# Low parts of two MLP weights formed by GpSimd, the high part of w_in by ScalarE at another place of its queue

**Trace summary.** How to read it: one execution, slowest core, us unless ns; L and a number is a source line. 1 busy time by engine, 2 the same in 40 slices (tenths; PEclk the granted TensorE clock), 3 DMA queues, 4 the chain that set the end, 5 groups by cost and what they waited for, 6 DMA issues and landing times. The chain is left out here.

```text
span 441.6 us, 13097 instructions
## 1 busy us (share of the span) xinstructions
PE 382.5 (87%) x5539; PEld 364.1 (82%) x5540; DVE 290.7 (66%) x537; ACT 230.5 (52%) x433; POOL 67.7 (15%) x76
## 2 busy tenths in 40 slices
PE   3387848999999999999999943799999998999991
PEld 3386838889989889999889933699999998999991
DVE  5999797588959478931246357696596774647650
ACT  2438342377733366633345732386596594548640
POOL 3100200000020000010000032705144243210201
PEclk9999997999999999999999975599999999999998
DMA  7995000590110270110000159336728738080000
GB/s 154 328 247 138 3 3 4 111 317 4 39 39 5 53 165 1 38 39 5 3 1 0 37 198 386 100 107 226 271 84 304 254 118 309 25 304 20 27 2 25
DMA packets 22692, 49.62 MB, mean 112 GB/s; under 512 B 3892, under 2 KB 16240, under 8 KB 22160
## 3 DMA queue, kind: packets, MB, share of 16 engines
q1 hardware_dynamic: 19376, 43.72, 31.5%
q0 software_dynamic: 3136, 4.73, 3.4%
q10 hardware_dynamic: 128, 0.39, 0.3%
HBM read 44.30 MB, written 9.44 MB: 122 GB/s over the span
## 5 line engine op out<-in xcount | busy, mean ns | idle before, releaser
L1385 PE MATMUL PS<-xTh,w1h 128*128 128x224 f32 (+1 forms) x192 | 55.6, 290 | 4.1 <-DVE xTl L1293 1.8
L1386 PE MATMUL PS<-xTl,w1h 128*128 128x224 f32 (+1 forms) x192 | 55.3, 288 | 0.0
L1387 PE MATMUL PS<-xTh,w1l 128*128 128x224 f32 (+1 forms) x192 | 55.3, 288 | 0.0
L991 PE MATMUL PS<-w_in_h,mlpT 128*128 128x512 f32 x144 | 47.4, 400 | 0.0
L1385 PE MATMUL PS<-w2h,hTh 128*128 128x384 f32 x136 | 46.1, 339 | 0.0
L1387 PE MATMUL PS<-w2h,hTl 128*128 128x384 f32 x136 | 45.5, 335 | 0.0
L1386 PE MATMUL PS<-w2l,hTh 128*128 128x384 f32 x136 | 45.5, 334 | 0.0
L1385 PEld LDWEIGHTS PS<-xTh,w1h 128*128 128x128 f32 x192 | 37.9, 198 | 5.1 <-issue 2.1
L1299 DVE SCALAR_TENSOR_TENSOR hTl<-PS,hTh 128x384 fp32r<-128x384 f32 x64 | 35.3, 551 | 8.5 <-ACT hTh L1159 8.5
L1328 POOL DMA_INDIRECT out<-yo,oiu x24 | 24.0, 1000 | 99.1 <-ACT yo L1170 87.0
L1159 ACT ACTIVATE hTh<-PS 128x384 fp32r<-128x384 f32 x64 | 31.9, 499 | 13.5 <-PE PS L1387 10.9
(11 more groups left out here) (184 smaller groups left out, 884.5 us busy)
## 6 DMA issues: line engine op xcount, KB each, us to landing
w1r<-w SPq DMA_DIRECT2D x8, 1536.0 KB, 6.5
w2r<-w SPq DMA_DIRECT2D x8, 1536.0 KB, 10.6
KP<-kv SPq DMA_DIRECT2D x3, 1536.0 KB, 13.0
QT<-qt SPq DMA_DIRECT2D x6, 384.0 KB, 6.5
out<-zero SPq DMA_DIRECT2D x12, 192.0 KB, 2.7
x<-rowst SPq DMA_DIRECT2D x12, 192.0 KB, 1.9
XE<-w_out_t SPq DMA_DIRECT2D x1, 1536.0 KB, 6.4
QG<-w_out SPq DMA_DIRECT2D x1, 1536.0 KB, 11.5
```

The lines of the kernel that those rows point to most:

```text
L991: last = pe.matmul(PS[:, h_bank(n) + s, :], mlpT[:, n, x, c, :], w[:, c, o], start=(c == 0 and j == 0), stop=(c == KD - 1 and j == 2))
L1385: pe.matmul(out_ap, lhs[0], rhs[0], start=first, stop=False)
L1386: pe.matmul(out_ap, lhs[0], rhs[1], start=False, stop=False)
L1387: return pe.matmul(out_ap, lhs[1], rhs[0], start=False, stop=final)
```

**Timings so far.**

- time, median of 3 runs: 445.49 us (445.36 to 447.24)
- profiled execution: time / span: 443.64 us / 441.6 us
- PE (TensorE matmul) busy: 382.5 us, 87%
- DVE (VectorE) busy: 290.7 us, 66%
- ACT (ScalarE) busy: 230.5 us, 52%
- POOL (GpSimd) busy: 67.7 us, 15%

**Reference program.**

```python
# attention, per token t
y[:, :, t] = np.einsum('bhd,bhde->bhe', q[:, :, t], state)
v_old = np.einsum('bhde,bhd->bhe', state, kt)
state = state + bt[:, :, :, None] * np.einsum('bhd,bhe->bhde', kt, vt - v_old)
# first MLP, x: 1536 x 384, w_in: 384 x 1024, w_out: 1024 x 384
h = x @ w_in
solu = h * softmax(h)
ln = (solu - mu) / np.sqrt(var + 1e-06) * g_ln
x = ln @ w_out
# routed MLP: argmax expert of 8, capacity 384
out[i] = gate_w[i] * (relu(disp[e] @ w1[e]) @ w2[e])[pos[i]]
```

**Change tried.** GpSimd forms `w_out_l` and then `w_in_l`, behind its `strictly_lower(1)`; VectorE no longer does either. ScalarE forms `w_in_h` behind `lower_block(0)`, the last copy that joins the blocks of group 0's inverse, and no longer behind its first key copy. VectorE's key copies of group 0 get a wait for the first low part. GpSimd's next work (`clear_t(1)`) comes behind both subtractions.

```diff
@@ -304,11 +304,27 @@
                         pool.wait_ge(z_tt, g)
                     pool.affine_select(out=Ts, in_=As[:], compare_op=ALU.is_gt, fill=0.0, base=0, pattern=[[1, BL], [-1, BL]], channel_multiplier=0).then_inc(below, 1)
 
+                def w_out_low():
+
+                    pool.wait_ge(w_hi, 1)
+                    pool.tensor_tensor(w_out_l[:], w_raw, w_out_h[:].bitcast(F32), ALU.subtract).then_inc(w_lo, 1)
+
+                def w_in_low():
+
+                    pool.wait_ge(w_hi, 2)
+                    pool.tensor_tensor(w_in_l[:], w_in_raw, w_in_h[:].bitcast(F32), ALU.subtract).then_inc(w_lo, 1)
+
                 strictly_lower(0)
                 pool.wait_ge(consts2, 4)
                 pool.wait_ge(below, 1)
                 clear_t(0)
                 strictly_lower(1)
+                pool.wait_ge(z_tt, 1)
+                pool.wait_ge(below, 2)
+                w_out_low()
+                pool.wait_ge(w_lo, 1)
+                w_in_low()
+                pool.wait_ge(w_lo, 2)
                 for g in range(1, GROUPS):
                     pool.wait_ge(below, g + 1)
                     clear_t(g)
@@ -397,8 +413,6 @@
 
                 def attention(g):
                     keys(g, 0, 0)
-                    if g == 0:
-                        w_in_high()
                     values(g, 0)
                     state(g, 0)
                     keys(g, 1, 0)
@@ -518,6 +532,7 @@
                 roots(1)
                 cross_blocks(1)
                 lower_block(0)
+                w_in_high()
                 for g in range(GROUPS):
                     attention(g)
                     mlp(g)
@@ -622,6 +637,8 @@
                 def keys(g, t, c):
 
                     dve.wait_ge(k_solved, 4 * (TT * g + t + 1))
+                    if g == 0:
+                        dve.wait_ge(w_lo, 1)
                     dve.tensor_scalar(XK[0:R, t, c], xk_at(c)[0:R], -1.0, None, ALU.mult).then_inc(d_xk, 1)
 
                 def outputs(g, t):
@@ -644,8 +661,6 @@
                         lower(g + 1)
                         fold_steps(3)
                     keys(g, 0, 1)
-                    if g == 0:
-                        w_in_low()
                     if ahead:
                         fold_steps(2)
                         fold_steps(1)
@@ -689,11 +704,6 @@
                 last.then_inc(s_clear, 1)
                 dve.wait_ge(s_clear, 1)
 
-                def w_in_low():
-
-                    dve.wait_ge(w_hi, 2)
-                    dve.tensor_tensor(w_in_l[:], w_in_raw, w_in_h[:].bitcast(F32), ALU.subtract).then_inc(w_lo, 1)
-
                 systems(0)
                 scales(0)
                 lower(0)
@@ -707,8 +717,6 @@
                 mask_first()
                 systems(1)
                 lower_block(0)
-                dve.wait_ge(w_hi, 1)
-                dve.tensor_tensor(w_out_l[:], w_raw, w_out_h[:].bitcast(F32), ALU.subtract).then_inc(w_lo, 1)
                 for g in range(GROUPS):
                     ahead = g + 1 < GROUPS
                     attention(g)
```

**Outcome.** The edit cost 0.83% of the run time.

The kernel became slower: 449.33 us (447.15 to 450.26, 14 runs) against 445.68 us (442.45 to 449.62, 14 runs), a ratio of 1.0083 (95% interval 1.0063 to 1.0104). The profiled execution took 448.04 us, its span is 446.0 us.

A forecast was written before the change was run, and what follows sets the result against it. TensorE was taken to be held by VectorE's second key copy; removing 6.78 us from VectorE's queue lets TensorE resume 5.9 us earlier, less 1.4 us for an unpriced GpSimd operation: 4.5 us gained, 441.0 us, range 438.8 to 444.2.

The forecast's parts named there:

- What bounds the kernel there: Before the change TensorE stands 5.58 us until VectorE's second key copy ends at 66.91, behind both subtractions, scales and fold steps.
- ScalarE's move: Forming w_in_h, 2.76 us, fits into ScalarE's idle stretch from 49.40, ahead of its first key copy.
- GpSimd's price: About 1.24 ns an element for one input, twice that for two: 7.8 us for a subtraction of 3136 elements.
- The new waits for GpSimd's low parts: Key copies wait for GpSimd's first subtraction, ending near 55.3 as first key results arrive; output copies near 68 for the second, near 63.
- The step that failed: Second key copy follows first copy (0.7 us), fold and row steps (4.3 us), its own 0.7: ends near 61.0.
- The strongest way to the other side: GpSimd needs 16 us per subtraction; key copies start near 63.5, output copies near 79.5: about 450 us; slower given 0.04.

The follow-up runs named there:

- both kernels with VectorE's queue reordered: ScalarE's move alone plus VectorE's steps reordered, half of w_out_l early: 443.32 us against 444.92; the second also puts the first output copy before rows_of_t(2): 435.89 against 445.52.

**Why the prediction was wrong.**

**What bounds the kernel there: right.** The prediction had TensorE standing behind VectorE's second key copy. With `w_in_l` moved behind that copy, on VectorE, the time fell to 444.35 us against 444.92 (ratio 0.9959, 0.9929 to 0.9989), and with the VectorE queue reordered so that no copy is late it fell to 435.89 us (ratio 0.978).

**ScalarE's move: right that it is free, but it brings nothing by itself.** Forming `w_in_h` early on ScalarE, with both subtractions left on VectorE, gave 445.71 us against 445.87.

**GpSimd's price: nearly right.** The forecast was 7.8 us for 3136 elements, and the trace has 6.83 and 6.70 us. The Trainium skill, GPSIMD Engine Reference, section "Performance versus the Vector engine", gives 4497 ns for a two-input fp32 operation (an addition) on 2048 elements, 2.20 ns an element; 6.83 us over 3136 are 2.18, so the trace agrees.

**The new waits for GpSimd's low parts: right that they cost nothing.** The first subtraction ended at 54.67, before the first key results. With only `w_out_l` on GpSimd, the key copies waited for it as in the change, and the time was 445.53 us against 445.87. With only `w_in_l` on GpSimd, for which no key copy waits, it was 448.12 us.

**The step that failed** is the path of the second key copy. The prediction let it follow GpSimd's first result after the first key copy (0.7 us), the fold and row steps (4.3 us) and its own 0.7 us, so that "it ends near 61.0, and TensorE resumes 5.9 us earlier". It took VectorE's steps ahead of that copy at the lengths they had without GpSimd's work beside them: this cost stood at nothing in the path, and only 1.4 us came off the gain for an operation that it said no row priced.

In fact the main cause of the slower kernel is that VectorE stood while GpSimd subtracted. A scale step of 0.17 us lasted 2.80 us and ended 0.03 us after the first subtraction; another of 0.19 us lasted 6.50 us and ended 0.04 us after the second. VectorE left that third scale step at 61.49, where it had left it at 53.57 before: 7.92 us later. Of this it got back 3.62 us, since `w_in_l` (3.36 us and 0.26 us of waiting) no longer stood between; the second key copy ended 4.3 us later, at 71.22 and not at 66.91. (These 7.92 us include 2.31 us by which TensorE's blocks came later in this profile. They do not add to it, since VectorE would have stood until GpSimd's ends anyway: in a second profile the blocks came 0.8 us earlier and the copy ended at 71.32.)

At the first maximum of the MLP the difference was 4.0 us, and in the spans 4.4 us. The profile of before flatters this comparison, since TensorE stood 2.18 us within its small block products near 41 us in the change, and not at all there before; in the profile with ScalarE's move alone, where this gap was 1.04 us, the copy ended at 68.10, and the change's came 3.1 us after that. The medians put the loss at 3.65 and, on a second chip, at 3.75 us. The taking away of `w_out_l` from VectorE gave nothing, since VectorE then stood for the rest of the time that GpSimd needed for it.

Two runs show this hold apart from all else. A GpSimd subtraction added to the kernel before, whose result nobody reads, made VectorE's own `w_out_l` show 6.29 instead of 3.42 us and the kernel 0.36% slower (446.77 us against 445.87, ratio 1.0010 to 1.0062). The change with its subtractions cut into 14 pieces, the same work with the same waits, took 445.90 us against 444.92 (ratio 1.0015, 0.9993 to 1.0037). A third run agrees: with both key copies, which read PSUM, ahead of the scales, the change took 441.95 us where it took 449.27 on the same chip. The held steps were then off the path, but part of these 7.3 us is the better order itself.

The Trainium skill states this in SBUF — State Buffer, section "SBUF: two separate sides": VectorE and GpSimd have one pair of ports in common, an exclusive lock that the first to start keeps for its whole instruction, against VectorE instructions in a two-port mode, and against those with two SBUF inputs only when GpSimd reads SBUF too. The ends at 54.70 and 61.49 agree with it, the first of them if the one-input scale step ran in such a mode, which no run here shows by itself. Three GpSimd memsets (no input) added to the kernel before agree too: beside them VectorE's `w_out_l` with its two inputs kept 3.42 us, and the one-input scale step was held to 1.95 us. Two GpSimd multiplications by a constant in their place fit it only in part: `w_out_l` ended at 57.33, about 2 us sooner than the rule would have it (the first multiplication's end near 55.8 and 3.4 us more).

**The strongest way to the other side** was named as GpSimd needing 16 us for each subtraction. It missed the mechanism: the kernel got slower with GpSimd faster than forecast. The danger was not how late GpSimd's result is but what its running does to the engine that it was to relieve. The chance given to slower was 0.04, yet the trace of the kernel before shows the hold once, in the preparation of group 0, far ahead of the stretch where the change acts. GpSimd's and VectorE's timelines of before:

```profile
11.80 1.26 POOL L305 TENSOR_SCALAR_AFFINE_SELECT Tw<-As 128x1024 f32<-128x1024 f32 x1 [7.20 <-DVE As L541]
```

```profile
12.05 1.05 DVE L552 TENSOR_SCALAR nq<-nq 128x32 f32<-128x32 f32 x1 [0.33 <-ACT nq L333]
```

This is the same scale step that took 0.17 us at 52.93. Here it lasted 1.05 us and ended at 13.10, 0.04 us after GpSimd's select of an SBUF tile.

**What to carry to other kernels.**

Work moved from VectorE to GpSimd did not run in parallel to VectorE's work on SBUF: here 13.5 us of GpSimd subtractions held VectorE for 8.9 us (2.63 + 6.31) to relieve it of 6.8. Ask which VectorE steps will run beside it, and look in the trace for one small step that lasts longer once than elsewhere and ends with a GpSimd instruction. Steps that read PSUM, and here a transpose and a reciprocal, kept their times, so put those on the path next to GpSimd's work, or cut GpSimd's work into short instructions. Before moving work to another engine, look whether its place in the queue is at fault: with both subtractions left on VectorE but out of the way of the copies that TensorE waits for, the kernel took 435.89 us, 2.2% less than before and 3% less than the change; part of this seems to be TensorE's clock, which did not fall there.

**What the runs showed of the hardware that was not expected.**

- The hold lasted until GpSimd's instruction ended, 2.63 and 6.31 us on steps of 0.2 us, even for a step on 32 elements. The profile shows it as the step's own duration, with no idle time before it. The one exception is `w_out_l` beside GpSimd's multiplications, which ended about 2 us sooner.
- GpSimd was held by VectorE as well. In both kernels with VectorE's queue reordered, the first half of `w_out_l` began on VectorE just before GpSimd's select, which then lasted 2.74 us instead of 1.27. In the first of them, whose VectorE's and GpSimd's timelines follow, it ended 1.14 us after VectorE's end at 47.76:

```profile
45.99 1.77 DVE L715 TENSOR_TENSOR w_out_l<-QG,w_out_h 128x1568 fp32r<-128x1568 f32 x1
```

```profile
46.16 2.74 POOL L305 TENSOR_SCALAR_AFFINE_SELECT Tw<-As 128x1024 f32<-128x1024 f32 x1 [0.77 <-DVE As L540]
```

- A GpSimd memset left a VectorE subtraction of two SBUF tiles at 3.42 us, but held a VectorE scale step of one (1.95 us instead of 0.17).
- A GpSimd multiplication by a constant over 3072 elements took 8.0 and 9.3 us, more than the 6.70 us of a subtraction of two tiles; part of it may be waiting for VectorE. A subtraction with the same tile as both inputs took 5.30 us.
- TensorE's clock fell where it stood: within the idle stretches of 5.6 us (before) and 7.1 us (after) the granted clock fell from 1.00 to 0.50 (2.4 to 1.2 GHz), and it was back at 1.00 near 72 and 76 us. In the fastest kernel it never fell in that part; by the two reordered kernels' profiles that was worth 3.7 us, as much as the whole loss of the change (argued, since no run changed the clock alone). In the profile with ScalarE's move alone the clock stood at 0.50 from 28 to 56 us too, ahead of the stall. There it cost nothing that shows: TensorE's products with `TT` began at 46.20 us, against 46.16 at clock 1.00 in the profile with `w_in_l` behind the second key copy.
- One profile is not the median. From the end of the second key copy to the first maximum of the MLP it was 21.1 us before (66.91 to 88.03), 20.9 in the change (71.22 to 92.07) and 23.1 with ScalarE's move alone (68.10 to 91.21), whose medians don't differ from before. In the last the clock averaged 0.78 from 76 to 80 us, in the change 0.98 and before 1.00.
- TensorE had a gap of 0.35 to 2.2 us without a releaser within the small block products near 41 us in twelve of the fourteen profiles, but not in that of before nor in the fastest kernel's. What makes it wasn't tried.
